# Attention with value bursts regrouped from eight to six per head pair, and the preparation transposes moved into the two periods without values

### What is the reference?

```python
def _attn_ref(q, k, v):
    q_pool = q.reshape(B, H, S // 2, 2, D).mean(axis=3)
    scores = (1.0 / np.sqrt(D)) * np.matmul(q_pool, k.transpose(0, 1, 3, 2))
    attn = np.exp(scores - np.max(scores, axis=-1, keepdims=True))
    attn = attn / (np.sum(attn, axis=-1, keepdims=True) + 1e-09)
    return np.matmul(attn, v)
...
x = _moe_ref(attn_out as 2304 x 512, ...)
return _moe2_ref(x, ...)
```

### What was edited?

The key tiles of the value bursts are regrouped: three bursts of three key tiles for each of the two groups, where one burst of three and three of two stood. Counted in periods of the running pair, bursts stood in t = 6, 7, 0, 1, 2, 3, 4, 5; now they stand in t = 6, 7, 0, 2, 4, 5, so t = 1 and t = 3 have none (t = 8 had none and has none). K0 and K1 go to t = 1, after chunks 0 and 1, and Q0 and KQ to t = 3, after chunks 0 and 1. K0 and Q0 are now copied out by VectorE and K1 and KQ still by ScalarE.

```diff
-EXTRA = {(1, 1): "K0", (2, 1): "K1", (3, 1): "Q0", (4, 1): "KQ", (7, 1): "O0", (8, 1): "O1"}
+EXTRA = {(1, 0): "K0", (1, 1): "K1", (3, 0): "Q0", (3, 1): "KQ", (7, 1): "O0", (8, 1): "O1"}
 PREPS = ("K0", "K1", "Q0", "KQ")
-PREP_BY_ACT = ("K0", "K1", "Q0", "KQ")
+PREP_BY_ACT = ("K1", "KQ")
...
-PV = {6: (0, (0, 1, 2)), 7: (0, (3, 4)), 9: (0, (5, 6)), 10: (0, (7, 8)),
-      11: (1, (0, 1, 2)), 12: (1, (3, 4)), 13: (1, (5, 6)), 14: (1, (7, 8))}
+PV = {6: (0, (0, 1, 2)), 7: (0, (3, 4, 5)), 9: (0, (6, 7, 8)),
+      11: (1, (0, 1, 2)), 13: (1, (3, 4, 5)), 14: (1, (6, 7, 8))}
```

### What does the profiler show before the change?

How to read it: one execution, slowest core, us unless ns; L and a number is a source line. 1 busy time by engine, 2 the same in 40 slices (tenths; PEclk the granted TensorE clock), 3 DMA queues, 4 the chain that set the end, 5 groups by cost and what they waited for, 6 DMA issues and landing times. The chain is left out here.

```text
span 814.0 us, 16310 instructions
## 1 busy us (share of the span) xinstructions
PE 788.2 (97%) x5282; PEld 586.0 (72%) x5282; DVE 499.2 (61%) x968; ACT 460.9 (57%) x873; POOL 183.2 (23%) x246
## 2 busy tenths in 40 slices
PE   7999999999999999999999999987899999999997
PEld 6767777777777777777777777764334788888876
DVE  5656667666666676666766666633324566666665
ACT  4766666766666666666767666631124444433333
POOL 3541422513414225133152240000002330000000
PEclk9999999999999999999999999999799899999999
DMA  4738856374383463744735618449799001010110
GB/s 132 192 86 252 239 125 152 85 170 107 96 202 73 131 145 82 179 101 101 187 78 141 134 30 247 193 155 393 299 396 364 1 1 52 1 52 10 43 52 27
DMA packets 83031, 112.02 MB, mean 138 GB/s; under 512 B 45360, under 2 KB 47408, under 8 KB 82480
## 3 DMA queue, kind: packets, MB, share of 16 engines
q1 hardware_dynamic: 82832, 111.24, 48.0%
q10 hardware_dynamic: 160, 0.26, 0.1%
HBM read 71.37 MB, written 4.72 MB: 93 GB/s over the span
## 5 line engine op out<-in xcount | busy, mean ns | idle before, releaser
L561 PE MATMUL scores<-k_stack,q_stack 128*128 128x384 f32 x960 | 275.2, 376 | 4.8 <-DVE q_stack L778 2.6
L748 ACT COPY pt<-tbank 128x384 f32<-128x384 f32 x288 | 138.2, 480 | 153.7 <-PE tbank L498 153.7
L498 PE MATMUL tbank<-ident,probs 128*128 128x128 f32 x1296 | 219.5, 279 | 0.4 <-ACT probs L720 0.3
L498 PEld LDWEIGHTS tbank<-ident,probs 128*128 128x128 f32 x1296 | 156.6, 140 | 67.3 <-issue 41.9
L720 ACT ACTIVATE probs<-scores,neg_max 128x1152 f32<-128x1152 f32 x144 | 175.9, 1221 | 7.3 <-DVE neg_max L818 3.0
L594 PE MATMUL obank<-pt,v_in 128*64 128x320 f32 (+1 forms) x1152 | 167.3, 417 | 0.9 <-ACT o_t L735 0.9
L814 DVE TENSOR_REDUCE row_max<-scores 128x1 f32<-128x384 f32 x144 | 80.1, 556 | 118.1 <-PE scores L561 116.5
L561 PEld LDWEIGHTS scores<-k_stack,q_stack 128*128 128x128 f32 x960 | 147.9, 191 | 6.1 <-ACT k_stack L371 2.8
L807 DVE TENSOR_REDUCE row_max<-scores 128x1 f32<-128x768 f32 x144 | 136.6, 949 | 2.2 <-PE scores L561 1.6
L594 PEld LDWEIGHTS obank<-pt,v_in 128*64 128x64 f32 x1152 | 72.1, 136 | 58.1 <-issue 25.8
L869 DVE COPY pt<-tbank 128x384 f32<-128x384 f32 x144 | 80.2, 557 | 39.0 <-PE tbank L498 36.4
(11 more groups left out here) (216 smaller groups left out, 706.0 us busy)
## 6 DMA issues: line engine op xcount, KB each, us to landing
weights<-in_moe_w SPq DMA_DIRECT2D x7, 2048.0 KB, 11.5
v_in<-in_v SPq DMA_DIRECT2D x16, 576.0 KB, 4.0
k_in<-in_k SPq DMA_DIRECT2D x30, 288.0 KB, 5.0
k_stack<-k_hi SPq DMA_DIRECT2D x30, 288.0 KB, 3.6
k_stack<-k_lo SPq DMA_DIRECT2D x30, 288.0 KB, 3.5
q_in<-in_q SPq DMA_DIRECT2D x15, 512.0 KB, 5.2
slots_of_four<-in_moe_w SPq DMA_DIRECT2D x12, 512.0 KB, 10.9
q_stack<-q_hi SPq DMA_DIRECT2D x30, 144.0 KB, 3.3
```

Of the source, the lines that this page charges most:

```text
L498: last = nc.tensor.transpose(tbank[:, bank, cols], src, ident[0:rows, 0:rows])
L561: last = nc.tensor.matmul(scores[:, bank, 0:CH], q_stack[at.par][:, h, order, cols], k_stack[at.par][:, h, keys], start=(x == 0), stop=(x ...
L748: nc.scalar.copy(pt_out(at, e), pt_from(at, e)).then_inc(out_by_act, 1)
```

### How fast was the old version?

| What | Value |
|---|---|
| Median of 3 executions | 814.12 us (812.41 to 814.45) |
| Profiled execution | 815.96 us, its span 814.0 us |
| TensorE matmul (PE) busy | 788.2 us, 97% |
| VectorE (DVE) busy | 499.2 us, 61% |
| ScalarE (ACT) busy | 460.9 us, 57% |
| Mean granted TensorE clock | 0.987 |
| Period t = 0 of one pair (204.65 to 207.86 us) | 3.21 us |
| Period t = 1 (to 211.50): K0, burst of 8 x 256 columns | 3.64 us |
| Period t = 2 (to 215.89): K1, burst of 12 x 320 columns | 4.39 us |
| Period t = 3 (to 219.75): Q0, burst of 8 x 320 columns | 3.86 us |
| Period t = 4 (to 223.38): KQ, burst of 8 x 320 columns | 3.63 us |

### Did it help?

The edit cost 1.8% of the run time.

The changed kernel took 828.5 us (median of 4, 825.94 to 829.05) where the kernel before took 814.09 us: a ratio of 1.0175 (95% interval 1.0149 to 1.0201). It is slower, by 14.4 us; forecast were 6.4 us.

What follows compares the result with a forecast made beforehand. TensorE was taken to bound the attention part. About 0.45 us lost in each of 15 pairs and 0.64 us gained in the last summed to +6.4 us, 820.5 us, range 814.8 to 825.5.

Steps and rivals of the forecast that it cites:

- The saving of a burst: Attention, each pair: about 0.32 us a burst with its pauses; two bursts fewer save 0.64 us, about 10 us over 16 pairs.
- the waits: Periods 1 and 3, without a burst to hide the copies: 1.1 us of new waits a pair against 0.64 us saved.
- the length of period 1: Period 1: VectorE's copies in series delay K1 and the third main job, giving about 3.4 us where work is 2.9.
- The step that failed second: the last pair: Last pair of attention: it prepares nothing, so it was to gain 0.64 us.
- The other side that the forecast named: Periods 1 and 3: copies overlap score chunks better, waits under 0.3 us a pair, about 808 us; chance of faster 0.13.
- The forecast's terms: Attention: about 0.45 us lost in each of 15 pairs, 0.64 us gained in the last, written as +6.4 us.
- The sign: Whole kernel: the change makes it slower, chance 0.79; same 0.08, faster 0.13.
- the price of a wider burst: Value bursts on TensorE: 8 x 256 columns hold it 1.02 us, 12 x 320 hold it 1.76 us.
- the forecast's cost of a column: Value bursts on TensorE: equal cost per column, with about 0.17 us of each burst fixed.
- period 3 (3.27 for 3.3): Period 3: the same chain of copies with KQ gives about 3.3 us where its work is 2.7.
- the inverses of period 3: VectorE computes them in period 3, delaying its copy in period 4; the longer burst there was to cover that.

### Why the prediction had the right sign and less than half the size

**The main cause.** TensorE works through a fixed order of jobs, and each pair of heads takes nine periods. The two periods that lost their value burst (1 and 3) now wait for the copies of the preparation jobs that moved there, the transposes of the next pair's keys (K0 and K1 in period 1) and queries (Q0 and KQ in period 3). In period 1 TensorE has 2.9 us of work and takes 3.77 us; in period 3 it has 2.7 us and takes 3.27. Period 1 is one chain: K0's transposes, VectorE's copy of them (0.69 us), K1's transposes into the same bank, ScalarE's copy of those (0.59 us), then the first transposes of the next period into it again. In period 3 the chain goes through VectorE's copy of Q0 and its next copy (0.55 us), for which the third transposes of probabilities wait. With VectorE's two preparation copies cut to 64 of 512 columns, and no other operation shorter, the changed kernel fell from 828.5 to 816.45 us. That shows it: 12.1 of the 14.4 us lost hang on the length of these two copies (by the traces, 10.3 of the 12.3 us that the attention part lost).

**Each half of the change loses by itself.** With the six bursts alone the kernel took 818.39 us, 4.1 us more than the 814.25 us of before timed beside it; with the preparation jobs moved alone it took 826.66 us, 12.4 us more. Per pair the two cost 0.33 and 0.87 us, and together 0.91, so 0.29 us of their waits overlap.

**The saving of a burst was sized about right, and the waits eat it.** Forecast were 0.64 us a pair for two bursts fewer. In the last pair of before, which has no preparation jobs, period 1 takes 3.21 us with a burst of 8 x 256 columns, and three chunks take 2.05, so that burst costs 1.16 us; in the same way the others cost 1.37 (8 x 320), 1.59 (12 x 256) and 1.91 us (12 x 320). Eight bursts of before sum to 11.1 us and six to 10.5: 0.6 us saved, near the forecast. Against them stand waits of about 1.5 us a pair, where the forecast had 1.1.

**The step that failed first: the length of period 1.** It was forecast at about 3.4 us and took 3.77. The durations of the copies were right (0.69 and 0.55 us), but the forecast let each begin as soon as its transposes end, and in the pairs of the loop the copies of K0 and K1 began 0.2 us later. Each copy waits for the transposes and for two earlier transfers. In the loop the values of the two other waits are computed in registers behind the wait for the transposes: the trace has two register instructions of VectorE there (line 662, at 213.7 and 213.9 us), and then the copy at 213.94. Q0 and KQ reuse the registers and have no such lag. In the kernel before, the copy of K0 began 0.89 us after its transposes had started because it stood behind ScalarE's exponential, so the lag was hidden. With the waits in another order the period fell to 3.40 us and the kernel to 823.24 us. The term was mis-sized by 0.38 us in 12 pairs, 4.6 us.

That 3.40 us equals the forecast figure is in part luck. The forecast had the third transposes of probabilities at 2.55 to 2.67 us and the chunk behind them as the end of the period. With the lag gone K1 did start at 2.07 us, as forecast, and the third transposes at 2.56. With the 0.74 us from such transposes to the next period (210.76 to 211.50 us before) that would end at 3.30, an estimate. It was ScalarE's copy of K1, a wait that the forecast doesn't name, that ended the period at 3.40.

**The step that failed second: the last pair.** It was forecast to gain 0.64 us, since it prepares nothing, and it lost 1.1 (31.17 to 32.25 us). A period without burst and without preparation was taken at its TensorE work, 2.05 us, but takes 2.86: its third scores go into a bank that the running exponential (1.22 us) still reads. The forecast looked only at the copies' chain and never at the exponential's. The same limit is in the run with the six bursts alone: periods 1 and 3 take 2.88 us there where TensorE has 2.5 us of work, and that is why it loses. The other side that the forecast named, waits under 0.3 us a pair and about 808 us, didn't come: even with VectorE's copies cut short a pair took 32.87 us, about 0.8 over its TensorE work (32.70 less the 0.6 saved, an estimate).

**Where the 14.4 us are.** By the traces the attention part lost 12.3 us: 0.5 in the first two pairs, 10.9 in the 12 of the loop (12 x 0.91), 0.5 in the pair before the last, 1.1 in the last, less 0.7 in the rest behind it, which has fewer bursts too. The forecast's terms give 6.1 there (15 x 0.45 - 0.64; it wrote 6.4). The difference of 6.2 is 5.5 in the loop and 1.8 in the last two pairs, less 1.1 in the first two pairs and in the rest behind the last. The other 2.1 us of the 14.4 stand in no trace. The profiled execution of the changed kernel was the fastest of its four, 825.94 us, and its stage behind attention took 2.4 us less than before, though the change doesn't touch it. The mean granted clock in the first 100 us of that stage was 0.93 there and 0.91 before. The runs with the six bursts alone, the jobs alone and the waits in another order also had 0.91 and took 2.1 to 2.6 us longer than the changed kernel in that stage; the run with the copies cut short had 0.93 and took 1.2 longer. So the 2.4 us go with the clock of the one execution at least in part; no run separates it. Why the other three executions of the changed kernel took 2 to 3 us more stays open: their granted clocks were 0.990, 0.988 and 0.985 against 0.990.

**What held.** The sign; the saving of two bursts; the price of a wider burst (periods 0, 4, 5 and 7 took 3.64, 3.96, 3.96 and 4.08 us, within 0.02 of what the forecast's cost of a column gives); period 3 (3.27 for 3.3); and that the inverses of period 3 would cost nothing behind the longer burst. The Trainium skill, in "VectorE: DVE Perf Modes", section "The TRN2 errata — SBUF-src ops pay a fixed extra latency per instruction", gives a copy out of PSUM on VectorE 120 cycles and one for each element at 0.96 GHz. That would be an estimate of 0.66 us for 512 columns and 0.53 us for 384; the trace has 0.69 and 0.56, a little more each time.

### What carries over to other kernels?

In this kernel a long stretch of work on the bounding engine that needs no other engine was also the cover under which the others catch up. Before such stretches are merged, work out for each period that loses its cover every chain that ends in it (here the bank copies and the exponential), and take the longest, not the engine's own work. A period that is bound by another engine gives nothing back for TensorE work saved elsewhere. And where an operation waits for several things in a loop, and the values that it waits for are computed in registers, try the wait that comes last in time as the last in the program, with all registers computed ahead of it; it gave back 5.3 us here.

### What was not expected of the hardware?

How soon an operation started behind its last wait depended on how that wait was written. VectorE's 512-column copy began 0.64 us after its four transposes had started (they take 0.60) when it carried that wait itself, with the other waits ahead. It began 0.84 us after them when the values of two more waits were computed in registers in between. In the pair before the last the waits are on constants. The changed kernel, whose copy carries the wait for the transposes there, began after 0.64 us; with the waits in another order that wait came to stand in a separate instruction ahead of it, and the copy itself carried a wait already met and began after 0.73 us. That pair then took 33.50 us where it had taken 33.24:

```profile
476.84 0.60 PE L498 MATMUL tbank<-ident,k_in 128*128 128x128 f32 x4
477.57 0.69 DVE L665 COPY k_lo<-tbank 128x512 f32<-128x512 f32 x1 [0.41 <-PE tbank L498]
```

So the same edit gained 0.39 us a pair in the loop and lost 0.26 in an unrolled pair.
